# Two weight transfers issued ahead of two stores of gathered rows, and tail marks made one slot tile sooner

**Profiler page.** How to read it: one execution, slowest core, us unless ns; L and a number is a source line. 1 busy time by engine, 2 the same in 40 slices (tenths; PEclk the granted TensorE clock), 3 DMA queues, 4 the chain that set the end, 5 groups by cost and what they waited for, 6 DMA issues and landing times.

```text
span 956.2 us, 16674 instructions
## 1 busy us (share of the span) xinstructions
PE 918.4 (96%) x5139; PEld 760.7 (80%) x5140; DVE 442.5 (46%) x868; ACT 363.6 (38%) x795; POOL 504.3 (53%) x633
## 2 busy tenths in 40 slices
PE   5999999999999999799999999998899999999997
PEld 4888888878776788688888888887688878887886
DVE  5777888878886535422222222222443332423222
ACT  3777777787766122112222212221222222222221
POOL 5666777777761669969929191968881000000000
PEclk9999999999999999999999999999999999999999
DMA  9431432532202458686735243336332010001001
GB/s 206 145 63 44 83 74 56 150 86 46 47 10 81 142 180 281 229 270 242 235 124 174 88 161 104 137 140 217 104 97 55 22 45 23 23 1 45 0 1 45
DMA packets 102292, 102.19 MB, mean 107 GB/s; under 512 B 69712, under 2 KB 69712, under 8 KB 101712
## 3 DMA queue, kind: packets, MB, share of 16 engines
q1 hardware_dynamic: 90400, 73.27, 25.9%
q0 software_dynamic: 4480, 14.68, 5.2%
q10 hardware_dynamic: 7344, 13.37, 4.0%
HBM read 78.50 MB, written 22.81 MB: 106 GB/s over the span
## 4 chain that ended last, share of the span: by engine, by line
PE 85%; POOL 5%; DVE 3%; issue 2%; ACT 1%; DMA 1%; ACTq 0%; POOLq 0%; DVEq 0%; SPq 0%
PE sc_ps L1337 7%; PE o_ps L1385 7%; PE pt_ps L1374 6%; PE d_ps L1640 5%; PE d_ps L1641 5%; PE d_ps L1642 5%; PE h_ps L1460 4%; PE g_ps L1617 4%; PE h_ps L1462 4%; PE g_ps L1619 4%; PE g_ps L1618 4%; PE h_ps L1461 4%; PE y_ps L1499 4%; PE y_ps L1501 4%; PE y_ps L1500 4%; POOL w L590 3%
## 5 line engine op out<-in xcount | busy, mean ns | idle before, releaser
L590 POOL TENSOR_TENSOR w<-w_raw,w 128x1024 fp32r<-128x1024 f32 x72 | 172.5, 2396 | 6.0
L1106 DVE TENSOR_TENSOR ht_lo<-ht_ps,ht_hi 128x512 fp32r<-128x512 f32 x56 | 36.2, 687 | 218.1 <-ACT ht_hi L827 218.1
L504 POOL TENSOR_SCALAR w<-w_raw 128x1024 fp32r<-128x1024 f32 (+1 forms) x88 | 87.5, 994 | 83.2 <-PE y_ps L1501 67.8
L744 ACT ACTIVATE probs<-sc_ps,stats 128x768 f32<-128x768 f32 x96 | 95.4, 994 | 19.4 <-DVE stats L928 18.8
L1460 PE MATMUL h_ps<-w,xt_hi 128*128 (+1 forms) x224 | 90.4, 404 | 5.5 <-POOL w L590 3.5
L926 DVE TENSOR_REDUCE one_max<-sc_ps 128x1 f32<-128x768 f32 x96 | 91.9, 958 | 6.8 <-PE sc_ps L1337 3.9
L1499 PE MATMUL y_ps<-w,ht_hi 128*128 (+1 forms) x224 | 88.7, 396 | 2.6 <-DVE ht_lo L1106 2.5
L1374 PE MATMUL pt_ps<-ident,probs 128*128 128x128 f32 x576 | 87.9, 275 | 2.2 <-DVE turned_p L954 1.2
L832 ACT ACTIVATE y_sb<-y_ps 128x512 f32<-128x512 f32 x28 | 16.8, 598 | 192.3 <-PE y_ps L1501 192.3
L1500 PE MATMUL y_ps<-w,ht_hi 128*128 (+1 forms) x224 | 88.5, 395 | 0.0
L1501 PE MATMUL y_ps<-w,ht_lo 128*128 (+1 forms) x224 | 88.4, 395 | 0.0
(11 more groups left out here) (242 smaller groups left out, 1829.6 us busy)
## 6 DMA issues: line engine op xcount, KB each, us to landing
w_raw<-in_moe_w SPq DMA_DIRECT2D x32, 1024.0 KB, 5.2
y_slots<-y_sb ACTq DMA_DIRECT2D x28, 256.0 KB, 2.0
x_slots<-x_sb SPq DMA_DIRECT2D x27, 256.0 KB, 3.7
k_in<-in_k SPq DMA_DIRECT2D x32, 192.0 KB, 3.2
q_in<-in_q SPq DMA_DIRECT2D x32, 192.0 KB, 3.8
xg<-x_slots ACTq DMA_DIRECT2D x23, 256.0 KB, 3.2
w_raw<-in_moe_w_in SPq DMA_DIRECT2D x4, 1024.0 KB, 4.7
w_raw<-in_moe_w_out SPq DMA_DIRECT2D x4, 1024.0 KB, 5.4
```

Source lines behind the costliest of these rows:

```text
L590: G.tensor_tensor(lo, src, hi.bitcast(F32), ALU.subtract).then_inc(w_sem, 1)
```

**Old kernel.**

| | before |
|---|---|
| median of 3 runs | 958.71 us (957.73 to 958.75) |
| the profiled execution | 957.97 us, span 956.2 us |
| TensorE busy | 918.4 us (96%) |
| GpSimd busy | 504.3 us (53%) |
| VectorE busy | 442.5 us (46%) |
| ScalarE busy | 363.6 us (38%) |
| TensorE in the chain that ended last | 85% |
| GpSimd in that chain | 5% |
| by the timeline: split of piece 5 done, iota `tail_lanes` done | 336.6 us, 336.95 us |
| by the timeline: gather for slot tile 6 issued | 338.46 us |
| by the timeline: VectorE's work in the step of tile 1 done, its next work begins | 339.29 us, 348.38 us |
| 1 MB loads of expert weights | 32, each 5.2 us from issue to landing |

**Computes.**

```python
for e in range(E):                      # E = 8
    for k in range(2):
        mask = top2[:, k] == e
        h = np.maximum(x[mask] @ w1[e], 0.0)              # 512 -> 1024
        out[mask] += top2_w[mask, k, None] * (h @ w2[e])  # 1024 -> 512
...
h = x @ w_in                            # 512 -> 2048
g = h - np.tanh(h)
return g @ w_out
```

**Modification.** SyncE issues the loads of pieces 6 and 7 before the stores of slot tiles 5 and 6, where it issued them after. VectorE makes mark j at the end of the step of tile j + 1, where it made it at the end of the step of tile j + 2.

```diff
@@ -477,8 +477,7 @@
             for n in range(4, 8):
                 load_piece(n)
-                if n == 5:
-                    store_slots(*gathered_after(1, 0))
+            store_slots(*gathered_after(1, 0))
             for blk in range(2, E + 2):
                 load_piece(4 * blk)
                 load_piece(4 * blk + 1)
@@ -1204,8 +1203,8 @@
-                if isinstance(t, int) and 2 <= t < GROUP + 2:
-                    mark_tail(t - 2)
+                if isinstance(t, int) and 1 <= t < GROUP + 1:
+                    mark_tail(t - 1)
```

**Effect.** The edit saved 0.95% of the run time.

The changed kernel takes 949.35 us (median of four runs, 947.47 to 950.24), beside 958.25 us for the kernel before in the same comparison: a ratio of 0.9905, with a 95% interval of 0.9886 to 0.9924. That is 8.9 us less. The profiled execution took 950.23 us.

A forecast was written before the change was run, and what follows sets the result against it. The prediction took TensorE to bound the kernel (918.4 us busy of 956.2). Its terms 5.36 + 1.38 + 0.5 = 7.2 us led from 958.7 to 951.5 us, range 949.4 to 953.9.

The forecast's parts named there:

- The weight wait: Expert stage, weight splits: GpSimd's chain moves up about 8.8 us, TensorE's 3.47 us wait and slow matmuls go; 5.36 us gained.
- The wait for the mark: At 399.68, TensorE's wait for the last mark goes, as that mark is made one tile sooner; 1.38 us gained.
- the first found its iota done and VectorE free for it: First mark, needing the iota done at 336.95, begins near 339.3, 9 us before VectorE's next work; no new wait.
- The restart: Tile around the marks' turning, 4.13 us over ordinary: turning stays, part of TensorE's restart may go; 0.5 us gained.
- The side the prediction feared: Two 1 MB loads delay gathered rows of slot tiles 5 and 6, TensorE stalls, kernel about 961 us; slower had 0.02.
- Nothing was given back later: Behind this stretch, weights and stores move up at least as far as TensorE, so nothing should give the gain back.

**Where the prediction was right, and what it counted too small.**

The prediction took the gain for two stretches in which TensorE idles in the expert stage, 5.36 us and 1.38 us, added 0.5 us for a restart, and came to 951.5 us, range 949.4 to 953.9. The kernel took 949.35, a gain of 8.9 us, just below the range. Of the 2.15 us between, 1.7 are the restart, and 0.46 the kernel before, which took 958.25 us in the comparison and not the 958.71 that the prediction started from.

**The main cause of the outcome.** TensorE no longer stands still at two places. It waited for weights because two 1 MB loads were issued behind two stores, and these wait for gathers (the first of the loads was issued at 342.38 and now is at 330.59); the loads alone moved ahead took the tile with that wait from 17.59 to 12.25 us and the kernel from 959.06 to 951.58 us. And it waited for the last of the four marks that VectorE makes for the last two slot tiles, which TensorE turns between the steps of two tiles, with a restart behind it; with the marks made sooner as well, the next tile takes 12.78 us instead of 16.36, and the kernel 949.53 us when it was run again.

**The weight wait: right, in mechanism and size.** The prediction had GpSimd's chain move up by 8.8 us and TensorE's wait of 3.47 us vanish with the slow products behind it, for 5.36 us. Measured were 5.34 us. GpSimd's idle 8.78 us are gone, and the weights are ready at 377.45. TensorE asked for them 1.32 us after the copy of tile 4 before (382.06 against 380.74), which is about 383.0 now, so they have some 5.5 us of room. They came 0.9 us later than forecast, which is what this whole profile stands later from tile 0 on.

**The wait for the mark: right, 1.38 us.** TensorE no longer waits for a mark. As for the four marks that VectorE makes, the first found its iota done and VectorE free for it, as was argued: it was made from 340.15 to 345.20, and VectorE's next work began at 349.32.

**The restart: the step that failed.** The tile around the turning of the marks took 4.13 us over an ordinary one, of which 1.38 were the wait. Of the other 2.75 us the prediction let 2.25 stay, as the turning itself and a part of a restart, and counted 0.5 us as gained, a size that it took from no row. Only 0.55 us stayed (12.78 against 12.23), and 2.20 went (3.58 less 1.38): the term was too small by 1.7 us. Behind the wait the profile of before has 1.70 us of issue time, time in which TensorE waits for nothing that the profile shows; it is gone after. With the term as measured the sum is 5.34 + 3.58 = 8.92 us, and the measured gain is 8.9.

What stands behind it: at that place TensorE's sequencer itself stood at the wait. Only after the mark could it go on, make its two reads of an expert's number (0.30 us each, one of them 0.59 in the profile of before; the second starts 0.6 to 1.0 us after the first) and feed the array again. Before, these reads lie at 399.9 and 400.9, behind the mark's end at 399.62; after, at 390.8 and 391.6, while the array still has two to three microseconds of products queued. The Trainium skill, "Perfetto Trace Analysis", section "Sequencer-only Instruction (DRAIN, etc)", says that an instruction which the sequencer handles alone waits for its semaphores and runs in the sequencer, which fetches the next one only then; the positions of the reads agree with it: in four profiles in which the mark came too late, the first read begins 0.1 to 0.3 us after the mark's end.

Three runs show that the cost follows the mark's lead and not the wait that the array shows. With the loads alone, the array idled 0.19 us for a mark that ended at 393.94, and the restart still cost 1.42 us of issue time: the tile was 2.08 us longer than with both parts. With the loop over tiles started later too, the mark happened to be done at 391.49, 1.33 us before the array turned it, and nothing was lost; TensorE's first read began at 391.5 there, with the mark's end and while the array still worked off 1.3 us of products, so the sequencer had waited for the mark by itself. And with a last mark made twice and the loop later, the mark ended at 392.73, no wait showed on TensorE's products at all (the turning began 0.06 us after the mark), and 0.99 us of issue time stood there nevertheless: the tile was 1.38 us longer than with both parts. From the mark's end to the next product it took 2.13 us with the loop's start between (twice; 2.42 us in the profile of before, with its read of 0.59 us), and 1.71 us without, in one profile. My own first explanation, that it was the loop's start, is therefore true for some 0.4 us only. Of the 1.71 us, some 1 us goes by until the end of the second read (392.8 to 393.7), and some 0.7 us from there to the next product; what fills those 0.7 us isn't resolved.

**The side the prediction feared: not met.** It feared that the two loads, in flight beside the gathers of slot tiles 5 and 6, would hold up their rows. Their stores were issued at 343.33 instead of 340.44, but no wait of TensorE for rows shows up: tiles 1 to 4 keep their distance (54.46 us from the copy of tile 0 to that of tile 4, against 54.48), tile 5 takes the ordinary 12.25 us, and tile 6 only the 0.55 us more of the turning.

**Nothing was given back later.** From tile 6 to tile 25 both kernels take 232.9 us.

**A value read from one profile.** The wait for weights was 3.47 us in the profile of before and 5.19 us in that of the kernel with the marks alone, whose order of loads is that of before; GpSimd's list had begun 2.2 us later there. So the 5.36 us were a draw from a spread. That 5.34 us were measured shows that the wait and its slow products went whole, since the same profile of before stands in both numbers; it does not show that 5.36 us is the usual size.

**What to carry to other kernels.**

A wait on TensorE is priced by more than its idle time: look at what the sequencer still has to do behind it before the next product (register reads, a loop's start), and take the issue time that stands right behind the wait as part of its cost: here 1.70 us behind a wait of 1.38. The data should arrive ahead of the sequencer, not ahead of the array: here about 1.3 us of lead over the array just sufficed, and none or less cost 1.4 to 2.2 us beyond the wait that was shown. In a queue that works in program order, a load that needs nothing new should not stand behind a store that waits for another engine.

**What the runs showed of the hardware.**

The same operation of VectorE on the marks (128x256, f32, two inputs) took 0.43 us or 2.57 us. In the run with the loads alone it ran from 391.37 to 393.94, beside a split of GpSimd from 391.26 to 393.65; in the run with the loop later it took 0.43 us at 391.06, when GpSimd had just gone over to gathers. The timeline of POOL with the loads alone:

```profile
391.26 2.39 POOL L589 TENSOR_TENSOR w<-w_raw,w 128x1024 fp32r<-128x1024 f32 x1
```

So VectorE's end follows that of GpSimd's operation by 0.29 us. In both runs VectorE began the last mark 4.8 us ahead of the copy of tile 5, but its three operations took 4.93 us together in the first and 3.31 us in the second. So the mark was ready 0.10 us after that copy in the one and 1.53 us ahead of it in the other, where TensorE paid for no restart. The Trainium skill, "SBUF — State Buffer", section "SBUF: two separate sides", says that the two engines share one pair of ports as an exclusive lock: a VectorE operation with two inputs in SBUF and a GpSimd operation that reads SBUF do not run side by side, and whichever starts first holds the pair for its whole length. These rows agree: GpSimd's began 0.11 us before VectorE's, and VectorE's took 2.57 us.

TensorE's slow stretch behind one and the same wait came at different places. The wait is the one of 2.49 us for tile 27's hidden values, which both kernels have. In the profile of before, the products right behind it took 0.63 us (663.36 to 665.92); in that of after they kept 0.39 us, and the lower level (granted clock 0.50, 1.2 GHz) came from 665 to 670, behind a further wait of 4.11 us. So the distance from tile 26 to tile 27 was 10.7 us and 9.12, but from tile 25 to the end both took 308.6 to 308.9 us. This does not come with the change: its second profile had 10.69 us again. Nor is it always paid back: with the loads moved ahead and the loop later the distance was 9.08 us, and from tile 25 to the end it took only 307.1 us.
